# Six score products of late attention pairs computed in the first slots, kept in DRAM and read back

## The edit

The scores of pairs 21, 25, 29, 33, 23 and 31 are made by TensorE in slots 0 to 3 from a query tile and key columns that are loaded for this alone. ScalarE copies them to SBUF, SyncE writes them to DRAM (`s_d`), and reads each pair back in the slot before its search, behind that slot's other transfers. VectorE's search waits for this load in place of ScalarE's copy. The products of zeros in the first slots become fewer, and half of the buffers for raw w_out chunks change place with the other half.

```diff
+        AHEAD = (21, 25, 29, 33, 23, 31)
...
-        WARM, FILL, PACED = 8, (0, 20, 14, 8, 8), (8, 6, 5)
+        WARM, FILL, PACED = 8, (4, 0, 9, 3, 3), (2, 6, 5)
...
+        def made(n):
+            return n - sum(m < n for m in AHEAD)
...
+            def load_ahead(i):
+                t, pr = AHEAD[4 * i] // PR, AHEAD[4 * i] % PR
+                sp.dma_start(kT[:, 1, pr, :], k[1, pr]).then_inc(ld_qk[i], 16)
+                src = (q[t:t + 4] if i == 0 else q[t:t + 3:2])[:, :, pr, :].rearrange("t p n -> p t n")
+                sp.dma_start(q_ahead[i][:], src).then_inc(ld_qk[i], 16)
+            def keep_scores(i):
+                sp.wait_ge(ac_t, 2 * i + 2)
+                sp.dma_start(s_d[i], s_ahead[i % 3][:].rearrange("p h s -> p (h s)")).then_inc(st_s[i % 3], 16)
+            def load_scores(n, head):
+                sp.wait_ge(po_p, 2 * (n - 2) + head + 1)
+                sp.dma_start(s_sb[:, (2 * n + head) % 4, :], s_d[AHEAD.index(n)][:, head * S:(head + 1) * S]).then_inc(ld_s[head], 16)
...
             for n in range(LAST + 1):
                 slot_loads(n)
+                if n + 1 in AHEAD:
+                    for i in range(3):
+                        sp.wait_ge(st_s[i], 32)
+                    for head in range(2):
+                        load_scores(n + 1, head)
...
+            def scores_ahead(i):
+                pr = AHEAD[i] % PR
...
+                        mm = nc.tensor.matmul(ps[:, 2 * head + half, 0:HALF], q_ahead[i // 4][rows, i % 4, :], kT[rows, 1, pr, cols],
+                                              start=True, stop=True)
+                mm.then_inc(pe_t, 1)
...
             def first_slot(n):
                 if n == 0:
                     scores(1)
+                    for i in range(3):
+                        scores_ahead(i)
+                        zeros(ps_y[:, FS:FS + P], FILL[0])
+                    scores(2)
...
-                if n < LAG_AB - 1:
-                    scores(n + 2)
-                if n:
+                    if n < LAG_AB - 1:
+                        scores_ahead(n + 2)
                     weighted_sum(n - 1)
+                    if n < LAG_AB - 1:
+                        scores(n + 2)
...
-                if n + 1 < NP:
+                if n + 1 < NP and n + 1 not in AHEAD:
                     scores(n + 1)
...
-                        dve.wait_ge(ac_s, 2 * n + i + 1 if n else 1)
+                        if n in AHEAD:
+                            dve.wait_ge(ld_s[i], 16 * (sorted(AHEAD).index(n) + 1))
+                        else:
+                            dve.wait_ge(ac_s, copied_scores(n, i) if n else 1)
```

More of the change, by code:

```diff
@@ L16, with build @@
 EPS = 1e-9
-def build(nc, dims, q, k, v, w_a, w_b, w_out, probs, w1, w2, wo_d, x2_d, out):
+def build(nc, dims, q, k, v, w_a, w_b, w_out, probs, w1, w2, wo_d, x2_d, s_d, out):
     B, H, S, D = dims
@@ L103, in build @@
         xT_lo = sb("xT_lo", [P, 2, DK, P], F32R)
+        ab_at = top[0]
         a_sb = sb("a_sb", [P, FS])
@@ L121, in build @@
         kt1_at = att_at + 4 * PR * S
-        wo_raw = [at(f"wo_raw{i}", [P, DM], F32, kt1_at + 4 * DM * i if i < 4 else v1_at + 4 * DM * (i - 4)) for i in range(RAWS)]
-        assert 16 * DM <= 4 * PR * S and 4 * DM * (RAWS - 4) <= 4 * (KC - 1) * H * D
+        wo_raw = [at(f"wo_raw{i}", [P, DM], F32, v1_at + 4 * DM * i if i < 4 else kt1_at + 4 * DM * (i - 4)) for i in range(RAWS)]
+        assert 4 * DM * (RAWS - 4) <= 4 * PR * S and 16 * DM <= 4 * (KC - 1) * H * D
         top[0] = ring_at + max(4 * DK * FS * RAW, 8 * DM * RING)
+        AHEAD = (21, 25, 29, 33, 23, 31)
+        q_ahead = [at("q_ahead0", [P, 4, P], F32, kt1_at), at("q_ahead1", [P, 2, P], F32, kt1_at + 8 * S)]
+        s_ahead = [at(f"s_ahead{i}", [P, 2, S], F32, (v1_at, ab_at, w_end)[i]) for i in range(3)]
+        assert 16 * P <= 4 * S and 8 * S <= 12 * FS and 8 * S <= 4 * (KC - 1) * H * D
         RAWS1, SUMS1 = 4 * HK * P * 4, 3 * HK * P * 4
@@ L217, in build @@
         ld_q, ld_q0 = [sem("ld_q_0"), sem("ld_q_1")], sem("ld_q0")
+        ld_qk = [sem("ld_qk0"), sem("ld_qk1")]
+        st_s = [sem(f"st_s{i}") for i in range(3)]
+        ld_s = [sem("ld_s0"), sem("ld_s1")]
         ld_w = [sem(f"ld_w{i}") for i in range(RAW)]
@@ L227, in build @@
         st_out, ve_last = sem("st_out"), sem("ve_last")
-        pe_s, pe_pT, pe_x = (sem(n) for n in ("pe_s", "pe_pT", "pe_x"))
+        pe_s, pe_pT, pe_x, pe_t, ac_t = (sem(n) for n in ("pe_s", "pe_pT", "pe_x", "pe_t", "ac_t"))
         pe_i, ac_i, po_pick, po_z = (sem(n) for n in ("pe_i", "ac_i", "po_pick", "po_z"))
@@ L289, in unit, with copied_scores @@
             return n if 0 <= n < NP else None
+        def made(n):
+            return n - sum(m < n for m in AHEAD)
+        def copied_scores(n, head):
+            return 2 * made(n) + head + 1 if n < NP and n not in AHEAD else 2 * made(min(n, NP))
         def units_of(n):
@@ L378, in load_slice @@
                 sp.dma_start(w_raw[i % RAW][:], (w_a, w_b)[w][c]).then_inc(ld_w[i % RAW], 16)
+            def load_ahead(i):
[9 more added lines that the diff above has]
+                sp.dma_start(s_sb[:, (2 * n + head) % 4, :], s_d[AHEAD.index(n)][:, head * S:(head + 1) * S]).then_inc(ld_s[head], 16)
+            KEPT_BEHIND = {3: (0,), 4: (1, 2), 6: (3,), 7: (4,)}
             load_k(0)
@@ L383, in _ @@
             load_slice(0)
+            load_ahead(0)
             load_k(2)
@@ L389, in _ @@
             load_q(1)
+            load_ahead(1)
             for i in range(RAW, len(SLICES)):
@@ L392, in _ @@
                 load_slice(i)
+                for j in KEPT_BEHIND.get(i, ()):
+                    keep_scores(j)
             sp.dma_start(pr_raw[:], probs.rearrange("(t p) e -> p t e", p=P)).then_inc(ld_p, 16)
@@ L430, in slot_loads @@
                 if n == NP + 1:
-                    sp.wait_ge(pe_s, NP)
+                    sp.wait_ge(pe_s, made(NP))
                     sp.wait_ge(pe_x, NP)
@@ L434, in slot_loads @@
                 if n == 3:
-                    for g in range(RAWS):
+                    sp.wait_ge(st_s[0], 32)
+                    for g in range(4):
                         load_chunk(g)
@@ L441, in slot_loads @@
                 if n and n % PR == 0 and n // PR + 1 < NT:
-                    sp.wait_ge(pe_s, n)
+                    sp.wait_ge(pe_s, made(n))
                     load_q(n // PR + 1)
+                if n == 4:
+                    sp.wait_ge(pe_t, len(AHEAD))
+                    for g in range(4, RAWS):
+                        load_chunk(g)
+                    keep_scores(5)
                 if n == 10:
@@ L448, in slot_loads @@
                 if n == PR * (SPLIT + 2) + 1:
-                    sp.wait_ge(pe_s, PR * (SPLIT + 1))
+                    sp.wait_ge(pe_s, made(PR * (SPLIT + 1)))
                     sp.wait_ge(pe_x, PR * (SPLIT + 1))
@@ L515, in scores @@
                 if n:
-                    pe.wait_ge(ac_s, 2 * n)
+                    pe.wait_ge(ac_s, 2 * made(n))
+                if 2 <= n <= LAG_AB:
+                    pe.wait_ge(ac_t, 2 * (n + 1))
                 toks = [(slice(0, P), batch_of(t))]
@@ L527, in scores @@
                 mm.then_inc(pe_s, 1)
+            def scores_ahead(i):
+                pr = AHEAD[i] % PR
+                if i % 4 == 0:
+                    pe.wait_ge(ld_qk[i // 4], 32)
+                if i == 0:
+                    pe.wait_ge(ac_s, 4)
+                elif i < 3:
+                    pe.wait_ge(ac_t, 2 * i)
+                else:
+                    pe.wait_ge(ac_pT, 2 * (i - 2))
+                for half in range(2):
+                    cols = slice(half * HALF, (half + 1) * HALF)
+                    for head in range(2):
+                        rows = slice(head * D, (head + 1) * D)
+                        mm = nc.tensor.matmul(ps[:, 2 * head + half, 0:HALF], q_ahead[i // 4][rows, i % 4, :], kT[rows, 1, pr, cols],
+                                              start=True, stop=True)
+                mm.then_inc(pe_t, 1)
             def p_transpose(n, t):
@@ L535, in p_transpose @@
                     pe.wait_ge(ac_e, 2 * n + head + 1)
-                    pe.wait_ge(ac_s, 2 * min(n + 2, NP - 1) + head + 1)
+                    pe.wait_ge(ac_s, copied_scores(n + 2, head))
                     first = head * (S + KL)
@@ L848, in scores_out @@
             def scores_out(n, head):
-                act.wait_ge(pe_s, n + 1)
+                act.wait_ge(pe_s, made(n) + 1)
                 if n == head == 0:
@@ L854, in scores_out, with ahead_out @@
                 copy(s_sb[:, (2 * n + head) % 4, :].rearrange("p (a c) -> p a c", a=2), ps_sc[head], ACT.Copy).then_inc(ac_s, 1)
+            def ahead_out(i, head):
+                act.wait_ge(pe_t, i + 1)
+                if i >= 3:
+                    act.wait_ge(st_s[i % 3], 16)
+                copy(s_ahead[i % 3][:, head, :].rearrange("p (a c) -> p a c", a=2), ps_sc[head], ACT.Copy).then_inc(ac_t, 1)
```

(16 more changed lines are left out.)

## The program it belongs to

```python
# q, k, v: (2, 8, 576, 64) float32
scores = (q @ k.transpose(0, 1, 3, 2)) / 8.0
kth = np.partition(scores, -32, axis=-1)[..., -32:-31]
scores = np.where(scores >= kth, scores, -1e9)          # only the top 32 of 576 stay
attn = np.exp(scores - scores.max(-1, keepdims=True))
attn = attn / (attn.sum(-1, keepdims=True) + 1e-9)
x = (attn @ v).transpose(0, 2, 1, 3).reshape(1152, 512)
x = ((x @ w_a) * (x @ w_b)) @ w_out                     # 512 -> 1536 -> 512
p = probs / (probs.sum(-1, keepdims=True) + 1e-9)
out = sum(p[:, e:e + 1] * (np.maximum(x @ w1[e], 0.0) @ w2[e]) for e in range(4))
```

## Baseline

| what | before |
|---|---|
| median of the timed runs | 797.16 us |
| span of the profiled execution | 795.2 us |
| PE busy | 776.9 us (98%) |
| DVE busy | 566.2 us (71%) |
| ACT busy | 442.7 us (56%) |
| POOL busy | 396.4 us (50%) |
| share of the chain that ended last | PE 89%, DVE 7% |
| scores (L525), PE | 4% of that chain |
| scaling of one head on POOL (L1502) | 1743 ns, x24 |
| granted TensorE clock | 9 or more tenths in all 40 slices |

### Profiler output for the unedited kernel

One profiled execution on the slowest core, in us unless ns is written; L12 is line 12 of the kernel. 1 busy time (PEld: TensorE's weight loads), 2 busy tenths in 40 slices (PEclk: granted clock), 3 DMA queues, 4 the chain that ended last, 5 costly groups with the idle time before them and its releaser, 6 DMA issues.

```text
span 795.2 us, 14373 instructions
## 1 busy us (share of the span) xinstructions
PE 776.9 (98%) x5206; PEld 688.4 (87%) x5206; DVE 566.2 (71%) x1153; ACT 442.7 (56%) x878; POOL 396.4 (50%) x351
## 2 busy tenths in 40 slices
PE   6789999999999999999999999999999999999998
PEld 6677788888888888889998889899989998989997
DVE  7999999999999999996438744554347443473424
ACT  5788877878787887778555413432234322342210
POOL 6788965666666666667343212652046501563100
PEclk9999999999999999999999999999999999999999
DMA  9432586444544754445775003200212001310101
GB/s 334 130 120 88 210 300 225 173 173 161 171 164 153 253 178 162 158 157 195 242 247 164 1 27 107 62 19 1 75 59 80 1 27 54 88 45 1 54 1 67
DMA packets 53910, 97.94 MB, mean 123 GB/s; under 512 B 5713, under 2 KB 29265, under 8 KB 53841
## 3 DMA queue, kind: packets, MB, share of 16 engines
q1 hardware_dynamic: 53696, 96.96, 36.2%
q10 hardware_dynamic: 144, 0.07, 0.0%
HBM read 86.00 MB, written 11.01 MB: 122 GB/s over the span
## 4 chain that ended last, share of the span: by engine, by line
PE 89%; DVE 7%; POOL 1%; ACT 1%; issue 1%; ACTq 0%; POOLq 0%; DVEq 0%
PE ps L796 24%; PE ps L729 21%; PE ps L629 18%; PE ps L614 10%; PE ps L574 5%; PE ps L525 4%; PE ps L543 4%; DVE m L1244 2%; DVE work L1250 2%; PE ps L583 1%; DVE work L1238 1%; POOL p_sb L1496 1%; DVE m L1231 1%; PE ps L635 0%; PE ps L649 0%
## 5 line engine op out<-in xcount | busy, mean ns | idle before, releaser
L1244 DVE MAX8 m<-work 128x8 f32<-128x576 f32 x216 | 152.9, 747 | 0.0
L729 PE MATMUL ps<-x_hi,w_hi 128*128 128x256 f32 (+1 forms) x448 | 132.8, 296 | 0.4 <-DVE u_sb L1366 0.4
L1496 POOL TENSOR_TENSOR p_sb<-s_sb,p_sb 128x576 f32<-128x576 f32 x72 | 101.4, 1429 | 56.4 <-ACT p_sb L860 56.4
L1594 POOL TENSOR_TENSOR u_sb<-u_sb,p_sb 128x256 f32<-128x256 f32 (+1 forms) x32 | 31.6, 987 | 161.0 <-DVE u_sb L1379 161.0
L796 PE MATMUL ps<-w_hi,h_lo 128*128 128x512 f32 x286 | 111.8, 391 | 0.0
L796 PE MATMUL ps<-w_lo,h_hi 128*128 128x512 f32 x286 | 111.6, 390 | 0.0
L796 PE MATMUL ps<-w_hi,h_hi 128*128 128x512 f32 x286 | 111.6, 390 | 0.0
L1250 DVE MATCH_REPLACE8 work<-m,work 128x576 f32<-128x576 f32 x144 | 106.3, 743 | 0.0
L1386 DVE TENSOR_TENSOR c_sb<-ps,p_sb 128x256 f32<-128x256 f32 (+1 forms) x32 | 14.7, 458 | 117.7 <-PE ps L729 117.7
L729 PEld LDWEIGHTS ps<-x_hi,w_hi 128*128 128x128 f32 x448 | 84.4, 188 | 2.1 <-DVE u_sb L1366 0.6
L1019 ACT ACTIVATE h_hi<-c_sb 128x256 fp32r<-128x256 f32 (+1 forms) x32 | 14.2, 444 | 119.3 <-DVE c_sb L1386 119.3
(11 more groups left out here) (153 smaller groups left out, 2056.6 us busy)
## 6 DMA issues: line engine op xcount, KB each, us to landing
wo<-wo_d SPq DMA_DIRECT2D x96, 512.0 KB, 5.0
w_raw<-moe_w_in SPq DMA_DIRECT2D x32, 256.0 KB, 3.2
w_raw<-moe_w_in SPq DMA_DIRECT2D x16, 512.0 KB, 4.8
wo_d<-wo SPq DMA_DIRECT2D x12, 512.0 KB, 3.8
w_raw<-moe_w_a_in SPq DMA_DIRECT2D x4, 768.0 KB, 5.6
w_raw<-moe_w_b_in SPq DMA_DIRECT2D x4, 768.0 KB, 5.3
wo_raw<-moe_w_out_in SPq DMA_DIRECT2D x12, 256.0 KB, 6.6
x_d<-x_out_sb SPq DMA_DIRECT2D x9, 256.0 KB, 2.3
```

The costliest lines, as they stand in the source:

```text
L729: mm = nc.tensor.matmul(ps[:, bank, 0:NH[g]], w, x, start=first and c == n == 0, stop=last and c == HK - 1 and n == 2, skip_group_check=True)
L1244: nc.vector.max(m8[:, par, i, 8 * r:8 * r + 8], work[:, i, :]).then_inc(ve_top, 1)
L1496: nc.gpsimd.tensor_tensor(p_sb[:, head, :], s_sb[:, (2 * n + head) % 4, :], p_sb[:, head, :], ALU.subtract).then_inc(po_p, 1)
```

## A guess before measuring

TensorE and VectorE run nearly side by side; the parked scores' late return decides. Stalls of 3.6 or 6.2 us less 1.17 lose 2.4 or 5.0 us per pair, three of each, about 22 us: 819 us, range 804 to 831.

## Measured

Slower: a run takes 3.8% more time than it did.

With the change the kernel takes 827.38 us (median of 4 runs, 827.19 to 828.05) against 797.12 us before; the ratio is 1.0379, with a 95% interval of 1.0365 to 1.0392. The loss is 30.3 us.

What follows compares the result with a forecast made beforehand.

Steps and rivals of the forecast that it cites:

- the forecast's strongest rival: Transfers pass each other in the queue, scores land within 3 us, nobody waits: about 791 us; chance of faster 0.11.
- When the scores are back: Later slots: first head lands 8.6 us (pairs 23, 31, 33) or 11.3 us (21, 25, 29) after slot start, wanted at 5.
- the query tile: Slots 20, 24 and 28: standing behind the chunks and ahead of the parked scores, it takes 7.9 us to land.
- the term for the chunks: Chunks ahead of the parked scores in the same queue take 5.2 us to land, after the slot's send ends.
- the forecast's estimate for its own bytes: Load of parked scores: about a microsecond for its own 295 KB.
- How the wait reaches TensorE: Transposes wait for reciprocal and scaling, start 18.5 or 21.1 us after slot start, where TensorE would stand at 14.9.
- The forecast's own stalls: TensorE at the transposes of the six pairs: 3.6 us in three, 6.2 us in three, before subtracting 1.17 us each.
- The first slots: Early scores fill time in which TensorE ran zeros and VectorE set the pace: next to nothing expected.
- The 7 us of scores: Six later slots: 1.17 us of scores each leaves TensorE's time, 7 us in all.

## Review

### Why the prediction was right, and what it left out

The forecast was 819 us, slower, with a range of 804 to 831 us; the kernel took 827.38 us. The main cause of the 30.3 us is the place of the parked scores in the transfer queue: the loads that bring them back from DRAM are issued behind three 512 KB chunk reloads, in three slots also behind a query tile, take 6.6 us to land, and VectorE waits 32.3 us for them in all. With only the loads moved ahead of the chunks, still waiting for the send, the kernel took 795.78 us; with them moved to the head of the slot as well, 792.74 us, 4.4 us faster than before the change. The same data over the same detour through DRAM is a gain or a loss by its place in the queue alone. The last of these runs also bears out the price of the forecast's strongest rival, about 791 us if the scores land within 3 us: they landed in 3.3 us.

- **When the scores are back: right.** The forecast had the first head land 3.6 us too late where only chunks stand ahead, and 6.2 us where the query tile does too. VectorE waited 4.0, 5.1 and 5.0 us in the three pairs of the first kind, and 6.1 us in each of the three of the second. With TensorE's clock held up by products of zeros (a run of 818.58 us), these waits were 3.5, 3.2 and 3.3 us, and 5.4, 4.2 and 5.3: the term for the chunks was right, and the query tile added 1 to 2 us, where the forecast had 2.7. The loads do not pass the transfers ahead of them here: in slot 24 the query tile, issued at 264.59 us, took 6.9 us, and the first head of the load, issued at 265.18, landed at 272.2, some 0.7 us behind it (the forecast's estimate for its own bytes was 1 us). The Trainium skill, "DMA: Bandwidth & Descriptors", section "Queues, rings and completion order", has it that each DMA engine consumes the descriptors of a ring in order, though a later one may finish its write first; the traces agree with the order: the same 288 KB landed in 6.6 us behind the chunks and in 2.9 us ahead of them.
- **How the wait reaches TensorE: right in kind, one step too late in the slot.** The forecast let TensorE stop at the transposes, which wait for a reciprocal inside the search. In four of the six slots it stopped earlier, at the up-projection, whose operand xT_lo VectorE also makes inside the delayed search: 17.5 of the 23.2 us. The forecast's own stalls sum to 29.4 us (three of 3.6 and three of 6.2), 6.2 us more than measured.
- **The lower clock: left out.** Behind each stall the granted clock fell, to means of 0.53 to 0.64 over the next few us, which is mostly 1.2 GHz in place of 2.4, and an up-projection of 2.1 us took up to 4.2. By the trace that is 11.8 us. With products of zeros sized to end about when the operand comes, the clock stayed at 1.00 and the kernel took 818.58 us: 8.8 us came back, so at least these are on the path. What became of the other 3.0 us wasn't settled: in five of the six slots no idle time was left behind the zeros, and in the traced execution, the shortest of the four, 10.6 us came back. The Trainium skill, "TensorE: Matmul & The Clock Gate", section "HAM oscillation — how this bites in real kernels", describes a kernel that waits for a transfer again and again and restarts at the lower clock each time; here TensorE waits for an operand that VectorE makes late, and the trace shows the slow restart six times.
- **The first slots: nearly nothing was forecast, 2.3 us were measured.** With the early scores, copies and stores alone, and nothing read back, the kernel took 799.48 us against 797.15. VectorE waits 2.15 us for ScalarE in that run, 1.17 us in the changed kernel, and ScalarE for a slice of w_b that lands later than before; that the loads for the early scores push it back fits the order of issue, and wasn't tested alone.
- **The 7 us of scores: right, as far as the sum shows.** With the loads on time the kernel was 4.4 us faster than before the change, which is 7 us less the 2.3 us of the first slots, to within 0.3 us. No run measures the 7 us alone.

The sum as measured: 7.0 us saved, 23.2 us of stalls, 8.8 to 11.8 us of lower clock and 1.2 to 2.3 us at the start make a loss of 26 to 30 us; 30.3 us were measured. So the total came out 8 us over the forecast because terms of 10 to 14 us, the lower clock above all, were missing, while the stalls were put too high by 6. That the forecast came this close is in part luck, for the two errors work against each other: with the stalls at their measured 23.2 us its own sum would have been 813 us, 14 us under the measured time, and its range reached only 12 us above its middle.

### What to carry to other kernels

A small load that an engine needs soon must be priced with everything that stands ahead of it in its queue, and with the wait that lets the last of that be issued; moving these loads to the head of their slot changed this kernel by 34.6 us. Before parking data, ask which engine reads it, what that engine makes for others inside the same piece of work, and take the earliest of those as the deadline. When a wait reaches TensorE, count the slower restart behind it as well as the idle time.

### What the runs showed of the hardware

The granted clock fell behind stalls as short as these: TensorE stood still for 2.14 us, ran four transposes, stood still for another 0.37 us, ran the other four, and the next twelve products took 3.56 us in place of 2.1, at a mean granted clock of 0.64 from 256.0 to 260.7 us. It came back within a few us: behind the stall that ended at 279.21 us, one up-projection (4.21 us) and the transposes (1.50 us) were slow, and the next up-projection took 2.12 us. A product of two 128x128 blocks of zeros took 0.22 us and shows as two instructions.
